# A fused attention and feed-forward kernel: GpSimd's block reordered, q and k assembled in two groups, calls in a head rearranged

### Which function is being tuned?

```python
q_assign = np.argmax(np.einsum('bhsd,hcd->bhsc', q_n, c_n), axis=-1)   # 16 clusters
k_assign = np.argmax(np.einsum('bhsd,hcd->bhsc', k_n, c_n), axis=-1)
mask = q_assign[:, :, :, None] == k_assign[:, :, None, :]
scores = scale * np.matmul(q, k.transpose(0, 1, 3, 2))
scores = np.where(mask, scores, -1000000000.0)
attn = np.exp(scores - np.max(scores, axis=-1, keepdims=True))
attn = attn / (np.sum(attn, axis=-1, keepdims=True) + 1e-09)
x = np.matmul(attn, v)                    # then heads side by side: 1536 x 512
h = x @ w_in                              # 512 -> 2048
g = np.where(h >= 1, h, np.where(h <= -1, 0.0, (h + 1) ** 2 / 4))
x = g @ w_out                             # 2048 -> 512
xn = x / np.sqrt(np.mean(x * x, axis=-1, keepdims=True) + 1e-06) * rms_g
a = xn @ w_gate                           # 512 -> 1536
out = (a / (1 + np.exp(-a)) * (xn @ w_val)) @ w_out2
```

### What was edited?

Only the attention stage's blocks are edited. SyncE's transfers that assemble q and k go out in two groups, those that need only `atile` first and those that need `btile` second, and their place beside the loads, the half-output move and the mask transfers changes by block. On GpSimd, `early` and the ranking product stand ahead of the values and outputs in even blocks, and the ranking ahead of `early` in odd ones. On TensorE, ScalarE and VectorE the same calls stand in another order. The diff is cut: blocks 14 and 15 (`NH - 2`, `NH - 1`) are rearranged in the same way on all engines, and the bodies of GpSimd's helpers are as they were.

```diff
@@ -478,48 +478,105 @@
                 sp.dma_start(o2raw[f % NO2][:, :], w_out2[f * P:(f + 1) * P, :]).then_inc(out_loaded[f % NO2], 16)
 
             def blk(n, u, fixed, pair):
-                if fixed == NH - 2:
-                    sp.wait_ge(qk_transposed, NH)
-                    sp.wait_ge(assignment_products, NH)
-                    sp.wait_ge(qk_assembled[1], filled(NH - 1, 1, DMAS))
-                    load_up(1)
-                if fixed == NH - 1:
-                    sp.wait_ge(v_split, NH)
-                    load_out1(1)
-                if on(fixed, "msk"):
+                def weights_ahead():
+                    if fixed == NH - 2:
+                        sp.wait_ge(qk_transposed, NH)
+                        sp.wait_ge(assignment_products, NH)
+                        sp.wait_ge(qk_assembled[1], filled(NH - 1, 1, DMAS))
+                        load_up(1)
+                    if fixed == NH - 1:
+                        sp.wait_ge(v_split, NH)
+                        load_out1(1)
+
+                def assemble(high):
+                    if not on(fixed, "msk"):
+                        return
                     h, s = n + 2, u
                     apart(sp)
-                    sp.wait_ge(qk_high_done, h + 1)
-                    sp.wait_ge(qk_low_done, h + 1)
-                    if fixed is None or fixed >= 0:
-                        sp.wait_ge(scores_done, NT * (n + 1))
-                    for dst, src in ((q1[0:D, s], atile[0:D, s]), (q1[D:P, s], btile[0:D, s]),
-                                     (k1[0:D, s], atile[D:P, s]), (k1[D:P, s], atile[D:P, s]),
-                                     (q2[0:D, s], atile[0:D, s]), (k2[0:D, s], btile[D:P, s])):
+                    if high:
+                        sp.wait_ge(qk_high_done, h + 1)
+                        if fixed is None or fixed >= 0:
+                            sp.wait_ge(scores_done, NT * (n + 1))
+                        moves = ((q1[0:D, s], atile[0:D, s]), (k1[0:D, s], atile[D:P, s]),
+                                 (k1[D:P, s], atile[D:P, s]), (q2[0:D, s], atile[0:D, s]))
+                    else:
+                        sp.wait_ge(qk_low_done, h + 1)
+                        moves = ((q1[D:P, s], btile[0:D, s]), (k2[0:D, s], btile[D:P, s]))
+                    for dst, src in moves:
                         sp.dma_start(dst.bitcast(F32), src.bitcast(F32)).then_inc(qk_assembled[s], 16)
-                if fixed is None or n + 4 < NH:
-                    load_qk(n + 4, u, None if fixed is None else n + 4)
-                if fixed is None or 0 <= n + 2 < NH and fixed != -2:
-                    load_v(n + 2, u, None if fixed is None else n + 2)
-                if on(fixed, "o"):
+
+                def next_qk():
+                    if fixed is None or n + 4 < NH:
+                        load_qk(n + 4, u, None if fixed is None else n + 4)
+
+                def next_v():
+                    if fixed is None or 0 <= n + 2 < NH and fixed != -2:
+                        load_v(n + 2, u, None if fixed is None else n + 2)
+
+                def move_half():
+                    if not on(fixed, "o"):
+                        return
                     mine, theirs = (slice(0, D), slice(D, P)) if u else (slice(D, P), slice(0, D))
                     apart(sp)
                     sp.wait_ge(output_copied, n)
                     if fixed is None or fixed >= 3:
                         sp.wait_ge(outputs_added, n - 2)
                     sp.dma_start(moved[mine, :], osb[1 - u][theirs, :]).then_inc(output_half_moved[1 - u], 16)
-                if on(fixed, "msk"):
+
+                def send_masks():
+                    if not on(fixed, "msk"):
+                        return
                     sp.wait_ge(mask_staged, n + 3)
                     sp.dma_start(q2[D:D + NC, u].bitcast(F32), stage[0:NC, :].bitcast(F32)).then_inc(qk_assembled[u], 16)
                     if fixed != -2:
                         sp.dma_start(k2[D:D + NC, u].bitcast(F32), stage[NC:2 * NC, :].bitcast(F32))\
                           .then_inc(qk_assembled[u], 16)
-                if fixed == -2:
-                    load_v(0, 0, 0)
-                if fixed == 0:
-                    load_gain()
-                    load_up(0)
-                    load_out1(0)
+
+                def behind():
+                    if fixed == -2:
+                        load_v(0, 0, 0)
+                    if fixed == 0:
+                        load_gain()
+                        load_up(0)
+                        load_out1(0)
+
+                if fixed == -3:
+                    next_qk()
+                elif fixed == -2:
+                    next_qk()
+                    behind()
+                    assemble(True)
+                    assemble(False)
+                    send_masks()
+                elif fixed == -1:
+                    assemble(True)
+                    next_v()
+                    assemble(False)
+                    send_masks()
+                    next_qk()
+                elif fixed == NH - 2:
+                    weights_ahead()
+                    move_half()
+                elif fixed == NH - 1:
+                    weights_ahead()
+                    move_half()
+                elif fixed == NH:
+                    move_half()
+                elif u == 0:
+                    assemble(True)
+                    next_v()
+                    assemble(False)
+                    next_qk()
+                    move_half()
+                    behind()
+                    send_masks()
+                else:
+                    next_v()
+                    assemble(True)
+                    assemble(False)
+                    next_qk()
+                    move_half()
+                    send_masks()
 
             blocks(sp, blk)
             sp.wait_ge(attention_written, 2 * ATT)
@@ -708,43 +765,43 @@
                     assign(n, u, fixed, range(0, NT // 2))
                     assign(n, u, fixed, range(NT // 2, NT))
                 elif fixed == -2:
+                    transpose_qk(n, u, fixed)
                     keep_busy(fixed, 0)
-                    transpose_qk(n, u, fixed)
-                    keep_busy(fixed, 1)
                     mask_t(n, u, fixed)
                     assign(n, u, fixed, range(0, NT // 2))
                     assign(n, u, fixed, range(NT // 2, NT))
+                    keep_busy(fixed, 1)
                     keep_busy(fixed, 2)
                     scores(n, u, fixed, pair, 5)
                 elif fixed == -1:
+                    scores(n, u, fixed, pair, 0)
+                    mask_t(n, u, fixed)
+                    scores(n, u, fixed, pair, 1)
                     transpose_qk(n, u, fixed)
-                    scores(n, u, fixed, pair, 0)
-                    scores(n, u, fixed, pair, 1)
                     scores(n, u, fixed, pair, 2)
                     scores(n, u, fixed, pair, 3)
-                    mask_t(n, u, fixed)
                     assign(n, u, fixed, range(0, NT // 2))
                     assign(n, u, fixed, range(NT // 2, NT))
                     scores(n, u, fixed, pair, 4)
+                    probs_t(n + 1, 1 - u, after, 0)
                     scores(n, u, fixed, pair, 5)
-                    probs_t(n + 1, 1 - u, after, 0)
                 elif fixed == NH - 2:
                     spread(n, u, fixed, pair)
+                    probs_t(n, u, fixed, 1)
                     pv(n - 1, 1 - u, before, 7)
                     pv(n - 1, 1 - u, before, 8)
                     scores(n, u, fixed, pair, 0)
-                    probs_t(n, u, fixed, 1)
+                    probs_t(n, u, fixed, 2)
+                    probs_t(n, u, fixed, 3)
                     pv(n, u, fixed, 0)
-                    probs_t(n, u, fixed, 2)
                     scores(n, u, fixed, pair, 1)
-                    probs_t(n, u, fixed, 3)
                     probs_t(n, u, fixed, 4)
+                    probs_t(n, u, fixed, 5)
                     pv(n, u, fixed, 1)
                     scores(n, u, fixed, pair, 2)
                     pv(n, u, fixed, 2)
-                    probs_t(n, u, fixed, 5)
+                    probs_t(n, u, fixed, 6)
                     pv(n, u, fixed, 3)
-                    probs_t(n, u, fixed, 6)
                     scores(n, u, fixed, pair, 3)
                     pv(n, u, fixed, 4)
                     probs_t(n, u, fixed, 7)
...
@@ -777,34 +834,34 @@
                     pv(n - 1, 1 - u, before, 8)
                 elif u == 0:
                     spread(n, u, fixed, pair)
+                    probs_t(n, u, fixed, 1)
                     pv(n - 1, 1 - u, before, 7)
                     pv(n - 1, 1 - u, before, 8)
                     scores(n, u, fixed, pair, 0)
-                    probs_t(n, u, fixed, 1)
+                    transpose_qk(n, u, fixed)
                     mask_t(n, u, fixed)
-                    transpose_qk(n, u, fixed)
```

(162 more changed lines are left out.)

84 lines of the change are left out of this document (19 added, 65 removed).

### What did one profiled run look like?

One profiled execution on the slowest core, in us unless ns is written; L12 is line 12 of the kernel. 1 busy time (PEld: TensorE's weight loads), 2 busy tenths in 40 slices (PEclk: granted clock), 3 DMA queues, 4 the chain that ended last, 5 costly groups with the idle time before them and its releaser, 6 DMA issues. The chain is left out here.

```text
span 827.0 us, 15397 instructions
## 1 busy us (share of the span) xinstructions
PE 807.3 (98%) x5377; PEld 734.8 (89%) x5377; DVE 646.2 (78%) x1219; ACT 490.7 (59%) x893; POOL 401.1 (48%) x355
## 2 busy tenths in 40 slices
PE   8999999999999999999999999999999999999998
PEld 6898899998898889998989899899889999999997
DVE  4799999998998897565665668997867787878666
ACT  3788878978898777655555558777432222222221
POOL 1134533336377963553362464876393561929000
PEclk9899999999999999999999999999999999999999
DMA  7766557547441100200200110110110201100112
GB/s 171 164 148 159 126 116 165 119 114 167 99 110 47 36 1 27 77 1 27 71 7 27 40 38 27 52 52 2 51 39 2 77 1 52 39 27 27 40 38 77
DMA packets 65507, 54.92 MB, mean 66 GB/s; under 512 B 30112, under 2 KB 52640, under 8 KB 65440
## 3 DMA queue, kind: packets, MB, share of 16 engines
q1 hardware_dynamic: 65264, 53.97, 26.0%
q10 hardware_dynamic: 176, 0.08, 0.0%
HBM read 27.30 MB, written 3.15 MB: 37 GB/s over the span
## 5 line engine op out<-in xcount | busy, mean ns | idle before, releaser
L874 PE MATMUL ps<-th,wh 128*128 128x256 f32 x840 | 239.5, 285 | 4.4 <-DVE pair L1684 1.3
L874 PE MATMUL ps<-tl,wh 128*128 128x256 f32 x840 | 237.6, 283 | 0.0
L874 PE MATMUL ps<-th,wl 128*128 128x256 f32 x840 | 237.6, 283 | 0.0
L874 PEld LDWEIGHTS ps<-th,wh 128*128 128x128 f32 x840 | 160.9, 191 | 9.5 <-issue 2.2
L874 PEld LDWEIGHTS ps<-tl,wh 128*128 128x128 f32 x840 | 161.0, 192 | 2.0
L874 PEld LDWEIGHTS ps<-th,wl 128*128 128x128 f32 x840 | 160.9, 192 | 0.0
L1502 DVE TENSOR_SCALAR_CACHE_REDUCE sf<-ps 128x768 f32<-128x768 f32 x96 | 91.5, 954 | 21.2 <-PE ps L605 19.9
L2115 POOL TENSOR_TENSOR wl<-wraw,wh 128x448 fp32r<-128x448 f32 x80 | 106.0, 1353 | 1.3
L978 ACT ACTIVATE pth<-ps 128x512 fp32r<-128x512 f32 x144 | 85.2, 592 | 25.8 <-PE ps L632 15.2
L1511 DVE TENSOR_TENSOR ptl<-ps,pth 128x512 fp32r<-128x512 f32 x144 | 95.9, 684 | 5.0 <-ACT pth L978 4.3
L988 ACT ACTIVATE pbuf<-sf,minn 128x768 f32<-128x768 f32 x96 | 89.2, 930 | 12.3 <-DVE sf L1502 12.2
(11 more groups left out here) (141 smaller groups left out, 1786.9 us busy)
## 6 DMA issues: line engine op xcount, KB each, us to landing
q<-atile SPq DMA_DIRECT2D x32, 192.0 KB, 3.7
k<-atile SPq DMA_DIRECT2D x32, 192.0 KB, 3.6
o1raw<-in_moe_w_out SPq DMA_DIRECT2D x8, 512.0 KB, 3.8
nat<-in_q SPq DMA_DIRECT2D x16, 192.0 KB, 3.8
nat<-in_k SPq DMA_DIRECT2D x16, 192.0 KB, 4.0
q<-btile SPq DMA_DIRECT2D x16, 192.0 KB, 3.1
k<-btile SPq DMA_DIRECT2D x16, 192.0 KB, 4.0
vnat<-in_v SPq DMA_DIRECT2D x16, 192.0 KB, 3.9
```

Of the source, the lines that this page charges most:

```text
L874: last = pe.matmul(dst[:, 0:HC], a[w][:, j, kt, :], b[c][:, j, kt, :], start=(opened and kt == 0 and i == 0), stop=(kt == KH - 1 and i == ...
```

### How fast was the old version?

| | |
|---|---|
| median of 3 runs | 827.2 us (826.78 to 831.46) |
| profiled execution: own time | 828.77 us |
| profiled execution: span | 827.0 us |
| TensorE busy in the span | 807.3 us (98%) |
| VectorE | 646.2 us (78%) |
| ScalarE | 490.7 us (59%) |
| GpSimd | 401.1 us (48%) |
| mean granted clock of TensorE | 0.991 |

### What was expected?

The prediction took the attention stage as bound by TensorE's own stream, with VectorE nearly as full, so only waits could be won: 827.2 - 2.1 - 0.5 - 2.0 = 822.6 us, between 814 and 833.

### What happened to the run time?

Faster: a run takes 0.77% less time than it did.

| | before | after |
|---|---|---|
| median, 9 runs each on one chip | 828.22 us (826.78 to 831.46) | 821.92 us (820.04 to 825.91) |
| ratio, after to before | | 0.9923, 95% interval 0.9900 to 0.9947 |
| profiled execution: own time, span | 828.77, 827.0 us | 822.42, 820.6 us |
| mean granted clock of TensorE | 0.991 | 0.998 |

The change makes the kernel 6.3 us (0.8%) faster; by the interval of the ratio, 4.4 to 8.3 us. Lines of the page after: span; busy time; granted clock in tenths over 40 slices, where the eight that before had in its second slice (20.7 to 41.4 us) is gone.

A forecast was written before the change was run, and what follows sets the result against it.

The forecast's parts named there:

- three waits: Two waits for mask transfers at the start and one for the ranking product in the middle: 2.1, 0.5, 2.0 us.
- the ranking product of block 10: In the middle, VectorE and TensorE wait 1.6 and 1.5 us for it; this should go, 2.0 us with clock.
- The start: Mask-transfer waits of 1.91 and 1.38 us: the second goes with its slow stretch (2.1), the first shrinks by 0.5.
- The order inside a head: Rearranged calls give fewer transpose-product switches in even blocks, more in odd; taken for nothing, 3 us either way.
- GpSimd's delayed value work: Values and outputs come some 12 us later in even blocks, still ahead of first use in the next block.
- The way to a slower kernel: VectorE, over 90% busy, meets later operands; some ten blocks stall 0.9 us, clock falls; slower by over 1%: 0.15.

### Why the forecast of 822.6 us came true, and which of its terms were wrong

The forecast was a gain of 4.6 us in three waits; the measured gain was 6.3 us (821.92 us, ratio 0.9923, 0.9900 to 0.9947), inside the range of 814 to 833 us. The total was nearer than its terms, and in part by luck: the forecast started from 827.2 us, the first three runs, and the kernel before has a median of 828.22 us in nine, so of the 1.7 us by which the gain was underrated 1.0 does not show in the time.

**The main cause is the ranking product of block 10.** Before the change GpSimd did 6.3 us of weight and input work ahead of it (198.36 to 204.64 us), VectorE waited 1.6 us for it and TensorE 1.45 us. Putting the ranking ahead of that work in this block alone, a move of two lines, made the kernel 4.1 us faster (ratio 0.9951, 0.9935 to 0.9967, so 2.7 to 5.4 us), about two thirds of the whole gain. The mechanism was forecast, the size not: the term was 2.0 us, of which 0.5 for the clock. Blocks 10 and 11 lost 3.3 us against their neighbours before (34.39 against 31.12 us): 1.45 and 0.27 us of waiting, and 1.6 us because the five groups of matmuls behind the gap took 3.64 instead of 2.04 us. The trace shows the granted clock at 0.91 in the 20 us from 202 us, and 1.00 once the ranking came first. In two other profiled executions of kernels with the old order in block 10 the same two blocks took 34.94 and 36.03 us, so the clock's part changes from one execution to the next. The Trainium skill, in "TensorE: Matmul & The Clock Gate", section "Part 1: The HAM clock gate", says that an idle stretch brings the lower clock and activity releases it; the trace agrees, with eight transposes at 1.80 us behind the gap and 1.05 where the wait was 0.44 us.

Two things in these blocks the forecast did not see. Of TensorE's 1.45 us, 0.8 us was not the wait for the ranking itself but two mask comparisons of VectorE that took 1.25 for 0.43 us beside GpSimd's value work. And the ranking move is enough to take the wait away, but not the only way: with the new calls of TensorE, ScalarE and VectorE alone, and the ranking as late as before, TensorE did not wait for the mask and the two blocks took 32.44 us. The full change brings them to 30.58, the ranking alone to 31.72.

**The start was forecast at 2.6 us and measured less, and loosely.** The waits for the mask transfers (1.91 and 1.38 us) did go, but waits of 1.17 us for the mask and 1.37 us for the low part of q and k took their place, which the forecast had not seen. The new order of blocks -2 and -1 alone gave 1.8 us (0.9978, 0.9961 to 0.9995); SyncE's new order alone, which shares those blocks, 1.9 us (0.9977, 0.9960 to 0.9994); taking the new order of blocks -2 and -1 out of the new kernel cost about 1 us (0.9938, 0.9921 to 0.9954); and with the ranking of block 10 already first, the start and SyncE's order together added nothing that can be told from zero (0.9947 against 0.9951). So a gain at the start of 2.6 us is not shown, and none is settled. The clock hides it: with the same new code at the start, two profiled executions had a granted clock of 1.00 between 10 and 22 us and reached block 2 at 60.66 and 61.07 us, three had 0.57 and reached it at 64.94 to 65.30. With the old start seven lay between, at 60.96 to 62.82 us. Why it falls in one and not in the other is open.

**The order inside a head was forecast at nothing, and GpSimd's delayed value work at harmless. Each is true only of both together.** GpSimd's order alone made the kernel slower, by 1.6 us (ratio 1.0019, 1.0006 to 1.0032); the calls of TensorE, ScalarE and VectorE alone came out at nothing (1.0001), a gain in blocks 10 and 11 against a loss in blocks 2 to 5; the two together gave 3.7 us (0.9955). The forecast had checked only deadlines, that the split values are there before their first use, and they were. It missed the collision: small operations of VectorE on data in SBUF, the mask comparisons and the one before the reciprocals, end only when the operation of GpSimd does that they start beside. With GpSimd's order alone the mask comparisons took 1.24 for 0.43 us and the operation before the reciprocals 0.73 for 0.17, and TensorE waited 0.56 us in every second block of the loop; with weight work in them, two blocks took 2.1 us longer (33.08 for 30.93, 31.30 for 29.16). When GpSimd's 1.84 us addition was cut to a 0.83 us copy, the comparisons were back at 0.43 us, the operation before the reciprocals at 0.17 (GpSimd was done before it began), and two blocks of the loop at 31.1 instead of 31.6 us. With the calls alone the operation before the reciprocals took 1.5 to 1.8 us and two early pairs of blocks 32.4 and 32.5 instead of 30.9. In the full change it stands where GpSimd is idle (0.17 us again, in block 11 too, where it still took 1.71 us without SyncE's new order). So the rearrangement is what lets GpSimd's new order pay. Whether it also gains something of its own is not shown: without it, but with SyncE's order, the start and the ranking of block 10, the kernel had a ratio of 0.9947 (0.9930 to 0.9963) against 0.9923 (0.9900 to 0.9947).

The Trainium skill has this rule twice. "GPSIMD Engine Reference", section "1. Specifications", names contention with VectorE's instructions that have two inputs in SBUF or run in a two-port mode, and "SBUF — State Buffer", section "Terms", says that the loser "**fully blocks**, it doesn't share bandwidth". The traces agree: comparisons of two tensors and a one-source `TENSOR_SCALAR` were held to the end of GpSimd's operation, within 0.3 us (whether the latter runs in a two-port mode no run shows), while a reduction (0.34 us) and a reciprocal (0.19 us), each with one input, never were.

**The way to a slower kernel, 838 us by stalls of 0.9 us per block from VectorE's fullness, did not come.** After the change VectorE is busy 37.25 and 37.28 us of 40 and TensorE 39.96. The direction had something in it, by another way: GpSimd's part of the change alone is slower, by the collision and not by fullness.

### What carries over to other kernels?

Before moving work on GpSimd, look not only at who waits for it but at what VectorE runs beside it in the new place: small operations on SBUF were held there to the end of GpSimd's (up to 1.8 us for 0.17), and a part that loses alone can gain with the part that moves those operations. A wait on a TensorE that is otherwise full costs more than its length; here 1.72 us of waiting cost 3.3 us, so price the slow groups behind the gap from their rows. When a change is large, try its cheapest single move first: one block's order gave about two thirds of it. And a part that measures as nothing can be a gain and a loss: read its stages before it is dropped.

### What did the runs show of the hardware?

- A one-input operation of GpSimd holds VectorE too: beside `wh` (128x1792, one input, 1.72 us) VectorE's comparison of 128x192 took 1.32 us instead of 0.36, and ten operations of 128x6 that started beside `o1h` (128x1024, one input, 1.05 us) took 0.20 to 1.08 us instead of 0.17 and ended 0.03 us after it.
- The same code at the start ran at a granted clock of 1.00 in two profiled executions and of 0.57 in three between 10 and 22 us, worth about 4 us at block 2, as much as the largest single edit here; stage marks of a single execution can't settle a start.
